# Two routed expert layers on one core: the order of the w1 and w2 loads of the second expert

## What was changed

In the branch for a free place, the load of w1 is issued before the load of w2 (and before the wait that stands ahead of w2 where `n > 1`) instead of after it. Both remain behind the wait for the first gather. The branch is taken for the second expert of layer 0 (`n` is 1) and of layer 1 (`n` is larger).

```diff
                         with sp.If(free < 1):
                             sp.wait_ge(x_gathered[0][planned], 16)
+                            expert_w1(place, read_layer, read_e)
                             with sp.If(n > 1):
                                 sp.wait_ge(w2_ready, NPC * (n - 1))
                                 expert_w2(place, read_layer, read_e)
                             with sp.If(n < 2):
 
                                 expert_w2(place, read_layer, read_e)
-                            expert_w1(place, read_layer, read_e)
```

## The computation

```python
# attention gives x (1536, 384); then, twice (the second with a capacity of 384 rows an expert):
logits = x @ w_gate                      # layer 0: + modality_bias[modality_id]
e_idx = argmax(logits, axis=1)
gate_w = softmax(logits)[row, e_idx]
for e in range(8):
    mask = e_idx == e
    h = maximum(x[mask] @ w1[e], 0)      # w1[e]: 384 x 1024, 1.5 MB
    out[mask] = gate_w[mask, None] * (h @ w2[e])   # w2[e]: 1024 x 384, 1.5 MB
```

## The kernel as it stood

| what | value |
|---|---|
| median of 3 runs | 376.99 us |
| the profiled execution, its own time | 375.66 us |
| its span in the profile | 373.7 us |
| granted TensorE clock, mean | 0.985 of full |
| TensorE busy | 349.8 us (94%) |
| VectorE / ScalarE / GpSimd busy | 206.2 / 136.9 / 164.8 us |
| chain that ended last: TensorE / DMA | 83% / 6% of the span |
| L1043, one logit product of VectorE | 553 ns, 112 of them |
| L1026, one half of h_lo | 692 ns, 54 of them |

### Its profile

One profiled execution on the slowest core, in us unless ns is written; L12 is line 12 of the kernel. 1 busy time (PEld: TensorE's weight loads), 2 busy tenths in 40 slices (PEclk: granted clock), 3 DMA queues, 4 the chain that ended last, 5 costly groups with the idle time before them and its releaser, 6 DMA issues.

```text
span 373.7 us, 10323 instructions
## 1 busy us (share of the span) xinstructions
PE 349.8 (94%) x3278; PEld 340.3 (91%) x3279; DVE 206.2 (55%) x537; ACT 136.9 (37%) x285; POOL 164.8 (44%) x294
## 2 busy tenths in 40 slices
PE   6789999899999999999999997899999999999990
PEld 5679989789999999999999996799999999999990
DVE  5877776878885545555555593835015554155110
ACT  4567776124552122212222341034215555155210
POOL 4999981435563333332222262426224544344311
PEclk9999999899999999999999999899999999999997
DMA  7989775689994111001102401197199995681100
GB/s 246 415 341 310 284 267 200 194 282 391 390 396 146 43 43 43 30 34 43 43 26 72 177 26 34 35 336 249 44 310 350 317 350 174 258 317 37 31 23 18
DMA packets 31472, 68.41 MB, mean 183 GB/s; under 512 B 5525, under 2 KB 21188, under 8 KB 31312
## 3 DMA queue, kind: packets, MB, share of 16 engines
q1 hardware_dynamic: 27696, 57.76, 43.4%
q0 software_dynamic: 3744, 10.23, 8.4%
HBM read 59.15 MB, written 10.14 MB: 185 GB/s over the span
## 4 chain that ended last, share of the span: by engine, by line
PE 83%; DMA 6%; DVE 3%; POOL 3%; issue 1%; ACT 1%; SPq 1%; POOLq 0%; ACTq 0%; DVEq 0%
PE p_h L1263 37%; PE p_o L1285 29%; DMA w_sb<-in_moe_w 3%; PE p_x L1133 3%; PE p_y L1159 3%; PE p_sc L1174 3%; PE p_xt L1240 2%; DMA nat<-in_rkv 2%; PE p_y L1144 1%; PE p_o L1094 1%; PE p_kv L1123 1%; DMA xg<-x_rows,src_idx 1%; POOL prod L554 1%; POOL prod L552 1%; PE p_sl L1207 1%
## 5 line engine op out<-in xcount | busy, mean ns | idle before, releaser
L1263 PE MATMUL p_h<-xT,w_sb 128*128 128x128 f32 x1296 | 149.3, 275 | 1.5 <-ACT xT L685 1.0
L1263 PEld LDWEIGHTS p_h<-xT,w_sb 128*128 128x128 f32 x1296 | 148.3, 192 | 2.2 <-issue 1.3
L1026 DVE SCALAR_TENSOR_TENSOR h_lo<-p_h,h_hi 128x512 fp32r<-128x512 f32 x54 | 37.4, 692 | 79.1 <-ACT h_hi L788 78.0
L1043 DVE CUSTOM_DVE_ANT_0 lg_prod<-y_row,wg_all 128x384 f32<-128x384 f32 x112 | 55.7, 553 | 41.7 <-ACT y_row L798 41.6
L1285 PE MATMUL p_o<-w_hi,h_hi 128*128 x216 | 75.2, 348 | 0.0
L788 ACT ACTIVATE h_hi<-p_h 128x512 fp32r<-128x512 f32 x54 | 32.3, 598 | 112.1 <-PE p_h L1263 112.1
L1285 PE MATMUL p_o<-w_hi,h_lo 128*128 x216 | 73.0, 338 | 0.0
L1285 PE MATMUL p_o<-w_lo,h_hi 128*128 x216 | 73.0, 338 | 0.0
L595 POOL TENSOR_TENSOR dst_mark<-zeros 128x1 f32<-128x1 f32 x54 | 14.8, 273 | 106.2 <-DVE y_row L1043 67.9
L874 DVE TENSOR_TENSOR w_lo<-w_raw,w_hi 128x1024 fp32r<-128x1024 f32 x36 | 42.0, 1221 | 7.5 <-ACT w_hi L685 7.5
L595 POOL TENSOR_TENSOR src_mark<-zeros 128x1 f32<-128x1 f32 x54 | 19.7, 365 | 48.3 <-PE p_xt L1240 33.0
(11 more groups left out here) (183 smaller groups left out, 360.1 us busy)
## 6 DMA issues: line engine op xcount, KB each, us to landing
w_sb<-in_moe_w SPq DMA_DIRECT2D x12, 1536.0 KB, 10.6
w_raw<-in_moe_w SPq DMA_DIRECT2D x12, 1536.0 KB, 10.7
nat<-in_rkv SPq DMA_DIRECT2D x11, 576.0 KB, 8.0
krT<-in_kr_by_dim SPq DMA_DIRECT2D x12, 512.0 KB, 7.0
x_rows<-x_rows SPq DMA_DIRECT2D x12, 192.0 KB, 3.0
out<-zeros SPq DMA_DIRECT2D x1, 2304.0 KB, 16.3
wg_all<-in_moe_w_gate_by_expert SPq DMA_DIRECT2D x1, 1536.0 KB, 8.0
xg<-x_rows,src_now POOLq DMA_INDIRECT x27, 4.0
```

Of the source, the lines that this page charges most:

```text
L1026: stt(h_lo[:, at, :], p_h[n][:, :, :], 0.0, h_hi[:, at, :].bitcast(F32), ALU.max, ALU.subtract).then_inc(h_ready[layer], 1)
L1043: last = nv.tensor_tensor_reduce(out=lg_prod[:, n, :], in0=y_row[par][:, 0:DM], in1=wg2_all[:, e, :], op0=ALU.mult, op1=ALU.add, scale=1.0 ...
L1263: last = mm(p_h[half][:, f, :], w1_sb[place][:, c, col:col + P], xT[:, c, :], start=(c == 0), stop=(c == DC - 1))
```

## A guess before measuring

The prediction took the kernel as bound by the tensor engine, with DMA saturated around the change. Plus 2.2 us, a little for layer 1 and a discount for an earlier w2 gave 379.0 us, range 376.8 to 380.3.

## Timing with the edit

The kernel now needs 0.68% more time.

| | before | after |
|---|---|---|
| median | 376.93 us (4 runs, 376.70 to 377.21) | 379.90 us (4 runs, 378.36 to 379.96) |
| profiled execution, own time / span | 375.66 / 373.7 us | 378.36 / 376.4 us |
| TensorE clock, mean | 0.985 | 0.980 |
| TensorE busy | 349.8 us | 352.9 us |
| VectorE / ScalarE / GpSimd busy | 206.2 / 136.9 / 164.8 us | 204.3 / 136.5 / 161.2 us |

The change made the kernel slower: the ratio is 1.0068 (95% interval 1.0046 to 1.0090), 2.97 us by the medians. The one profiled execution of after is also its fastest, 2.7 us of span over before.

The account below looks back on a forecast made before the run.

Parts of the forecast that it names:

- The gain on w1: Layer 0, tile 1's hidden products: w1 issued first removes the tensor engine's wait for it, about 0.6 us.
- Where w2 lands: Layer 0: w2, as second transfer, should land about where w1 does now, near 88.3 us.
- The path from the split to TensorE: Layer 0, tile 1: split from 88.3 us delays row, logits and h_lo; output products end at 100.5 instead of 98.3.
- Layer 1: Second expert's w2 in layer 1: late landing stops the scalar engine 3.6 us, nearly all absorbed without logits; 0 to 0.5 us.
- The other side: Layer 0: w2 second lands by 86 us, logits delay nearly vanishes, time 376.7 us; chances 0.25 the same, 0.07 faster.
- 2.2 us for tile 1: Layer 0, tile 1: output products end at 100.5 us instead of 98.3, plus 2.2 us.
- a discount for a w2 that lands sooner: Layer 0: an unsized deduction from the summed loss in case w2, issued second, lands sooner than near 88.3 us.
- the claim that nothing after tile 1 adds to this: Layer 0, after tile 1's output products: nothing later has slack to return the plus 2.2 us.

## Afterwards

### Why the prediction was right, and where it was short

The main cause of the measured outcome is the late split of w2 in layer 0. The transfer that is issued second lands near 88.5 us, and when that is w2, ScalarE starts its split at 88.61 instead of 84.47 us. VectorE then has the rest of the split, four logit products and h_lo in a row ahead of TensorE's output products, which begin at 95.97 instead of 94.03 us. Two runs show this cause. With the loads changed but those logit products moved behind h_lo, the loss up to tile 2 fell from 1.95 to 0.17 us, and the kernel was 1.27 us slower than the kernel before instead of 2.97. With the transfers in their old order and ScalarE's split held back by a wait alone, the kernel before became 3.91 us slower; in its profile 1.24 us of the loss was a lower clock in tile 1's output products.

- **The gain on w1.** The forecast was that TensorE's 0.6 us wait for w1 goes. It went: tile 1's hidden products follow the output products of tile 0 with no gap, at 87.92 us against 88.31.
- **Where w2 lands.** Forecast near 88.3 us, the time of the second transfer before. The split that waited for it began at 88.61, in a profile that runs 0.30 us later.
- **The path from the split to TensorE.** Forecast: row out at 91.9, VectorE free at 92.9, h_lo at 95.7 and 98.4, output products done at 100.5 us. Measured: 92.03, 93.20, 95.72, 98.24, and the next hidden products started at 100.58. That the last times agree this closely is in part luck: this profile is 0.30 us late from the attention stage on, and the wait between the two halves of the output products, forecast at 0.6 us, was 0.20. That ScalarE and VectorE keep their order is what makes a late w2 cost anything: the row whose products were done near 88.1 us came out only behind the split, at 91.47. The Trainium skill, Perfetto Trace Analysis, section Tensor Engine Instruction, calls the execution queues of these two engines strictly first in, first out; the trace agrees.
- **Layer 1.** Forecast 0 to 0.5 us, as its logits are absent. With the order changed only there the kernel took 376.17 us against 376.26. In the profile of the whole change ScalarE waits 3.75 us for w2 there, and TensorE's first three tiles keep their step (20.38 us against 20.35): h_lo is done 0.25 us before TensorE turns to the output products.
- **The other side.** The strongest way to no loss was w2 landing by 86 us. It did not, in any profile in which it was second: the earliest split of such a w2 began at 88.02 us.
- **The size: short by about 1 us.** The forecast was plus 2.0 us (379.0), the median plus 2.97 (379.90); the two profiled executions differ by 2.7. The sum had 2.2 us for tile 1 and a discount for a w2 that lands sooner. w2 did not land sooner, so the discount had no ground, but tile 1 cost 1.95 us from the first hidden product, and the two nearly cancel. The step that failed is the claim that nothing after tile 1 adds to this: tile 2 cost 0.42 us more (10.32 against 9.90 us from its hidden products to the next), a term that the sum did not have. Another 0.30 us between the two profiles lies in the attention stage, ahead of the change.
- **The clock.** A term for it was not in the sum either, and a gap on TensorE can take the clock with it. With the order changed in layer 0 alone, the profiled execution had the clock at 0.50 soon after 2.45 us of standing still, and tile 1's output products took 5.85 us instead of 4.61. The Trainium skill, TensorE: Matmul & The Clock Gate, Part 1, says that the gate's level follows how busy the array has been and that the number of slow products at a kernel's start differs between runs of one kernel. Here it differed in the middle of a kernel too: the profile of the change, whose work in layer 0 is the same, shows full clock behind a gap of 2.20 us.

What stays open: three of the four executions of the change took 379.85 to 379.96 us, the profiled one 378.36. The kernel before varies as much, though: its profiled execution took 375.66 us and its four others 376.70 to 377.21. So the 1.5 us need no cause that the change brought. They can be the clock behind the gap (1.24 us in each of two profiles of other kernels) or the attention stage, which ends at 76.40 to 78.56 us in eight profiles of kernels that are alike there. The mean granted clock does not tell them apart: the slowest execution of the change had 0.984, the fastest 0.980. With small products filling the gap, the clock stayed at 1.00 there in the profile and the time was still 3.70 us over the kernel before that ran beside it, so the clock in the gap was not shown to be the cause. Nor is the 0.4 us of tile 2 explained (0.19 us with the order changed in layer 0 alone): its output products start at 106.55 us, 0.62 us after its transposes (0.25 before), and the profile names no wait for h_lo or w2 there.

### What to carry to other kernels

When two transfers share saturated DMA engines, putting one first makes the other late; price the one that moves back by what its consumer has to do afterwards, not by when its last reader needs it. Here w1 is read at once and had 0.6 us to gain, while w2 has to pass through two in-order engines (3 us and 3.5 us of split) with other work queued behind it. A wait on an engine off the critical path costs nothing while the engines behind it have idle time in front of the next handover. In layer 1 a wait of 3.75 us was just covered. In layer 0, with four logit products more in between, 4.31 us of waiting on ScalarE left TensorE 2.20 us without work. So count the work between the wait and the handover.

### What was not expected of the hardware and the kernel

- Idle time of VectorE that looks free was in use. In the kernel before, eight logit products (3.9 us) run in VectorE's waits for h_hi; moving them behind h_lo, to free the path, made the kernel before 2.28 us slower.
- The granted clock fell to about 0.50 within 2 us after products had resumed, behind idle stretches of TensorE of 2.45 and 2.33 us in two executions, and stayed at 1.00 behind 2.20 us in another. Products took 0.32 us a step instead of 0.176 for about 3 us.
- The attention stage, the same in all kernels here, ended up to 2.2 us apart (76.40 to 78.56 us), with the clock at 0.50 from 10 to 20 us in the latest and at 1.00 there in the profile of before. The clock in that stretch is not the whole account: the profile that ended earliest had 0.69 from 15 to 20 us.
